# Attention and two gated layers on one core: the late probabilities are turned by VectorE and a way through DRAM

**Profiler page.** One profiled execution on the slowest core, in us unless ns is written; L12 is line 12 of the kernel. 1 busy time (PEld: TensorE's weight loads), 2 busy tenths in 40 slices (PEclk: granted clock), 3 DMA queues, 4 the chain that ended last, 5 costly groups with the idle time before them and its releaser, 6 DMA issues.

```text
span 965.0 us, 19544 instructions
## 1 busy us (share of the span) xinstructions
PE 925.8 (96%) x7688; PEld 709.1 (73%) x7688; DVE 651.3 (67%) x1391; ACT 602.4 (62%) x1189; POOL 89.6 (9%) x103
## 2 busy tenths in 40 slices
PE   6788897899999999999999999999999999999997
PEld 5577776677777777777777777777777777787664
DVE  5699869888866766666666676666766756673432
ACT  3797778777665666666666666656666655654443
POOL 1511411100000000000000000000000000000000
PEclk9899999999999999999999999999999999999999
DMA  9992521212110111011111111011101000000000
GB/s 261 299 296 70 137 54 36 53 48 67 36 34 23 23 15 28 29 23 14 24 33 23 15 22 34 23 15 25 34 2 34 4 23 1 3 12 12 1 23 22
DMA packets 96890, 46.65 MB, mean 48 GB/s; under 512 B 62176, under 2 KB 92960, under 8 KB 96800
## 3 DMA queue, kind: packets, MB, share of 16 engines
q1 hardware_dynamic: 96512, 45.41, 18.2%
q10 hardware_dynamic: 288, 0.00, 0.0%
HBM read 40.64 MB, written 4.72 MB: 47 GB/s over the span
## 4 chain that ended last, share of the span: by engine, by line
PE 81%; DVE 11%; issue 3%; DMA 2%; ACT 1%; SPq 1%; POOL 0%; DVEq 0%; ACTq 0%; POOLq 0%
PE psum L721 18%; PE psum L723 17%; PE psum L722 17%; PE psum L819 6%; PE psum L821 6%; PE psum L820 6%; PE psum L698 3%; DVE w_lo L1208 3%; PE psum L651 3%; PE psum L677 2%; DVE temps L1259 2%; DVE temps L1252 2%; DMA temps<-moe_w_in 1%; DVE score L1171 1%; PE psum L611 1%
## 5 line engine op out<-in xcount | busy, mean ns | idle before, releaser
L721 PE MATMUL psum<-x_hi,w_hi 128*128 128x256 f16 x576 | 158.7, 275 | 2.8 <-DVE x_lo L1192 2.5
L721 PE MATMUL psum<-g,w_hi 128*128 128x256 f16 x576 | 157.5, 273 | 3.5 <-issue 2.6
L722 PE MATMUL psum<-x_lo,w_hi 128*128 128x256 f16 x576 | 158.1, 274 | 0.0
L723 PE MATMUL psum<-x_hi,w_lo 128*128 128x256 f16 x576 | 158.0, 274 | 0.0
L721 PE MATMUL psum<-late,w_hi 128*128 128x256 f16 x576 | 157.0, 273 | 0.8 <-DVE late L1323 0.8
L722 PE MATMUL psum<-g,w_hi 128*128 128x256 f16 x576 | 157.4, 273 | 0.0
L723 PE MATMUL psum<-g,w_lo 128*128 128x256 f16 x576 | 157.4, 273 | 0.0
L723 PE MATMUL psum<-late,w_lo 128*128 128x256 f16 x576 | 157.0, 273 | 0.0
L722 PE MATMUL psum<-late,w_hi 128*128 128x256 f16 x576 | 157.0, 273 | 0.0
L975 ACT ACTIVATE temps<-psum,small 128x512 f32<-128x512 f32 x72 | 49.3, 684 | 139.7 <-PE psum L723 139.7
L1171 DVE CUSTOM_DVE_ANT_0 score<-psum,rel 128x256 f32<-128x256 f32 (+1 forms) x134 | 47.7, 393 | 100.0 <-PE psum L651 80.7
(11 more groups left out here) (144 smaller groups left out, 1872.1 us busy)
## 6 DMA issues: line engine op xcount, KB each, us to landing
late<-moe_w_in SPq DMA_DIRECT2D x13, 512.0 KB, 5.5
v_in<-v SPq DMA_DIRECT2D x19, 256.0 KB, 2.9
q_in<-q SPq DMA_DIRECT2D x16, 256.0 KB, 3.1
k_in<-k SPq DMA_DIRECT2D x16, 256.0 KB, 3.7
out<-final SPq DMA_DIRECT2D x16, 256.0 KB, 2.0
late<-moe_w_out SPq DMA_DIRECT2D x7, 512.0 KB, 3.9
w_hi<-moe_w_out SPq DMA_DIRECT2D x6, 512.0 KB, 6.2
w_lo<-moe_w_out SPq DMA_DIRECT2D x6, 512.0 KB, 7.2
```

The costliest lines, as they stand in the source:

```text
L721: pe.matmul(out_ap, ws[0], ms[0], start=first, stop=False, skip_group_check=True)
L722: pe.matmul(out_ap, ws[0], ms[1], start=False, stop=False, skip_group_check=True)
L723: return pe.matmul(out_ap, ws[1], ms[0], start=False, stop=last, skip_group_check=True)
```

**Timings so far.**

| | before |
|---|---|
| median of 3 runs | 965.68 us (965.5 to 967.47) |
| the profiled execution | 966.79 us, span 965.0 us |
| PE busy | 925.8 us (96%) |
| DVE busy | 651.3 us (67%) |
| ACT busy | 602.4 us (62%) |
| POOL busy | 89.6 us (9%) |
| moved by DMA | 46.65 MB, mean 48 GB/s |
| chain that ended last | PE 81%, DVE 11%, issue 3%, DMA 2% |

**Task.**

```python
scores = scale * q @ k.T                     # (4, 8, 576, 64), window of 128 keys
attn = softmax(where(mask, scores + bias, -1e9))
x = (attn @ v) -> (2304, 512)
h = x @ w_in                                 # 512 -> 2048
g = (a0 + a1*h + a2*h*h + a3*h*h*h) / (1 + |b0|*|h| + |b1|*h*h + 1e-6)
y = g @ w_out                                # 2048 -> 512
h = y @ w_in2
out = elu(h) @ w_out2
```

**Change tried.** Units 23 to 71 (`turned_late`) are no longer turned by TensorE. VectorE transposes their probabilities in squares of 32 by 32 into what was the first of two probability buffers, SyncE stores the result in DRAM (256 KB) and loads it back in four transfers of 64 KB each, one for each group of 32 partitions, so that the squares change places; the value matmul reads its moving operand as four runs of 32 columns. The exponents of these units all go to the second buffer. ScalarE's copy from PSUM is gone for them, and so are some waits on PSUM banks. SyncE's order in a slot changes: the y peaks go out first, the rows come in, the even output store moves to the end of the slot, and two loads of values move by a slot.

```diff
@@ -33,6 +33,7 @@
 XR = 2
 PIECE = 1024
 VP = 768
+SQ, QUADS = 32, P // 32
 SCALE = D ** -0.5
 MASKED = -1e9
 MASK, EVEN = 0x7F800000, 0x7F000000
@@ -65,8 +66,13 @@
 
 
 
+
+
 def turned_late(u):
     return FIRST + u + 1 >= LATE
+
+
+DIRECT = sum(not turned_late(u) for u in range(UNITS))
 
 
 def valued_late(u):
@@ -222,6 +228,9 @@
         out_scale = [cols(1) for _ in range(2)]
         y_bound = cols(1)
         bounds = [cols(8) for _ in range(2)]
+        prob_rows = nc.dram_tensor("prob_rows", (2, P, 4 * P), fp32, kind="Internal").ap()
+        squares = prob[:, 0, :, :].rearrange("p h c -> p (h c)")
+        probT_squares = probT[:, :, :, :].rearrange("p h j c -> p (h j c)").rearrange("p (a m) -> p a m", a=QUADS)
         y_rows = nc.dram_tensor("y_rows", (TILES, P), fp32, kind="Internal").ap()
         y_all = final[:, 0:P]
         ones = final[:, 2 * P:4 * P]
@@ -237,8 +246,7 @@
 
             return ps_u2 if n < LATE and n % 2 else ps_u1
 
-        def turn_bank(u):
-            return (ps_b if turned_late(u) else ps_o[0]).rearrange("p (h j c) -> p h j c", h=2, j=2)
+        turn_bank = ps_o[0].rearrange("p (h j c) -> p h j c", h=2, j=2)
 
         def pv_bank(u):
             return ps_a[:, 2 * P:3 * P] if valued_late(u) else ps_o[1][:, 0:P]
@@ -262,6 +270,7 @@
         q_turned, k_turned, qT_ready, kT_ready = sem("q_turned"), sem("k_turned"), sem("qT_ready"), sem("kT_ready")
         scored, biased, expd, recips = sem("scored"), sem("biased"), sem("expd"), sem("recips")
         probs_act = sem("probs_act")
+        squares_turned, rows_out, rows_back = sem("squares_turned"), sem("rows_out"), sem("rows_back")
         probs, pturned, pcopied, pv_done = sem("probs"), sem("pturned"), sem("pcopied"), sem("pv_done")
         x_high, x_ready = sem("x_high"), sem("x_ready")
         x_scaled = sem("x_scaled")
@@ -334,6 +343,18 @@
         def epoch(g):
             return 0 if g < QB else 1
 
+        def prob_of(u):
+            return prob[:, 1 if turned_late(u) else u % 2]
+
+        def chunk(g, j):
+
+            return (own(g) // P + len(places(g)) - 1 - j) % 2
+
+        def turned(g, h, j, mine):
+
+            c = 2 * h + chunk(g, j)
+            return probT_squares[:, mine, c * SQ:(c + 1) * SQ]
+
         def score_of(u):
 
             return score_too if u % 2 and FIRST + u < 0 else score
@@ -418,9 +439,25 @@
                 sp.wait_ge(w_lowed, lows_done(*([(3, 7)] + AGAIN)[AGAIN.index(key)]))
                 load_piece(w, n, again)
 
-            def bounce_y(i):
+            def rows_to_dram(u):
+                sp.wait_ge(squares_turned, u - DIRECT + 1)
+                if u >= DIRECT + 2:
+                    sp.wait_ge(rows_back, 16 * QUADS * (u - DIRECT - 1))
+                sp.dma_start(prob_rows[u % 2], squares).then_inc(rows_out, 16)
+
+            def rows_from_dram(u):
+
+                sp.wait_ge(rows_out, 16 * (u - DIRECT + 1))
+                sp.wait_ge(pv_done, u)
+                left = prob_rows[u % 2].rearrange("(a c) (b m) -> b c a m", a=QUADS, b=QUADS)
+                for b in range(QUADS):
+                    sp.dma_start(probT_squares[b * SQ:(b + 1) * SQ], left[b]).then_inc(rows_back, 16)
+
+            def peaks_to_dram(i):
                 sp.wait_ge(y_peaked, i + 1)
                 sp.dma_start(y_rows[i].rearrange("(p o) -> p o", o=1), y_part[:, i % 2:i % 2 + 1]).then_inc(y_out, 16)
+
+            def peaks_from_dram(i):
                 sp.wait_ge(y_out, 16 * (i + 1))
                 if i >= 2:
                     sp.wait_ge(stored, 16 * 2 * (i - 1))
@@ -454,15 +491,21 @@
             load_v(2)
             load_qk(2)
             for s in range(FIRST, LAST + 3):
+                u = s - FIRST
+                bouncing = (s - Y_BOUNCE) % FS == 0 and 0 <= (s - Y_BOUNCE) // FS < TILES - 1
+                if s == LATE:
+                    rows_to_dram(DIRECT)
+                if bouncing:
+                    peaks_to_dram((s - Y_BOUNCE) // FS)
+                if DIRECT < u <= UNITS:
+                    rows_from_dram(u - 1)
                 for key in AGAIN:
                     if SPLIT_AT[lows_done(*key) - 1] == s + 1:
                         load_piece_again(key)
-                if (s - U2 - FS) % FS == 0 and 0 <= (s - U2 - FS) // FS < TILES:
-                    store((s - U2 - FS) // FS, 0)
+                if bouncing:
+                    peaks_from_dram((s - Y_BOUNCE) // FS)
                 if (s - U2 - FS - 1) % FS == 0 and 0 <= (s - U2 - FS - 1) // FS < TILES:
                     store((s - U2 - FS - 1) // FS, 1)
-                if (s - Y_BOUNCE) % FS == 0 and 0 <= (s - Y_BOUNCE) // FS < TILES - 1:
-                    bounce_y((s - Y_BOUNCE) // FS)
                 for n in ((4, 5), (6,), (7,))[s] if 0 <= s < 3 else ():
                     sp.wait_ge(w_lowed, lows_done(0, n - 4))
                     load_piece(2, n, raw[2, n])
@@ -473,9 +516,9 @@
                 for g in range(3, BLOCKS):
                     if FIRST + 4 * g - 5 == s:
                         load_qk(g)
-                    if g <= FULL and FIRST + 4 * g - 4 == s:
+                    if g <= FULL and FIRST + 4 * g - (4 if FIRST + 4 * g - 3 <= LATE else 3) == s:
                         load_v(g)
-                    if g >= FULL and FIRST + 4 * g == s:
+                    if g >= FULL and FIRST + 4 * g + 1 == s:
                         load_v_tail(g)
                 if s == FIRST + 4 * FULL - 1:
                     tail_distances()
@@ -493,6 +536,10 @@
                     sp.wait_ge(w_lowed, lows_done(1, 7))
                     for n in range(4):
                         load_piece(3, n, raw[3, n])
+                if DIRECT < u < UNITS:
+                    rows_to_dram(u)
+                if (s - U2 - FS) % FS == 0 and 0 <= (s - U2 - FS) // FS < TILES:
+                    store((s - U2 - FS) // FS, 0)
             sp.wait_ge(stored, 16 * (FULL + B))
 
         @block.gpsimd
@@ -508,7 +555,7 @@
 
             def normalise(u):
                 nk, _ = scores(u // 4)
-                unit, both = prob[:, u % 2, :, 0:nk], slice(2 * (u % 2), 2 * (u % 2) + 2)
+                unit, both = prob_of(u)[:, :, 0:nk], slice(2 * (u % 2), 2 * (u % 2) + 2)
                 pool.wait_ge(recips, u + 1)
                 pool.tensor_tensor(unit, unit, recip[:, both].unsqueeze(2).broadcast_to([P, 2, nk]),
                                    ALU.mult).then_inc(probs, 1)
@@ -641,8 +688,6 @@
                     pe.wait_ge(biased, u)
                 if 0 < u + FIRST <= LATE:
                     pe.wait_ge(top_done, sum(at < u + FIRST for at in TOP_AT))
-                if u >= 2 and turned_late(u - 2):
-                    pe.wait_ge(pcopied, u - 1)
                 if u >= 3 and valued_late(u - 3):
                     pe.wait_ge(x_ready, u - 2)
                 halves = [(slice(h * D, (h + 1) * D), (ps_a, ps_b)[h]) for h in range(2)]
@@ -667,21 +712,22 @@
                 wait_probs(pe, u)
                 if u >= 1:
                     pe.wait_ge(pcopied, u)
-                if turned_late(u) and u + 1 < UNITS:
-                    pe.wait_ge(biased, u + 2)
                 if u >= -FIRST:
                     pe.wait_ge(qT_ready, made[4])
                 for h in range(2):
                     for j in range(len(places(g))):
                         c0 = (own(g) + (len(places(g)) - 1 - j) * P) % (2 * P)
-                        last = pe.transpose(turn_bank(u)[:, h, j, :], prob[:, u % 2, h, c0:c0 + P], ident)
+                        last = pe.transpose(turn_bank[:, h, j, :], prob[:, u % 2, h, c0:c0 + P], ident)
                 last.then_inc(pturned, 1)
 
             def pv():
                 u = made[2]
                 made[2] += 1
                 g, p = divmod(u, 4)
-                pe.wait_ge(pcopied, u + 1)
+                if turned_late(u):
+                    pe.wait_ge(rows_back, 16 * QUADS * (u - DIRECT + 1))
+                else:
+                    pe.wait_ge(pcopied, u + 1)
                 if p == 0:
                     for slot in ([g % RING] if g < FULL else range(RING)):
                         pe.wait_ge(v_loaded[slot], 16 * loads(slot, g))
@@ -695,12 +741,13 @@
                     for h in range(2):
                         c, to = (2 * p + h) * D, pv_bank(u)[h * D:(h + 1) * D]
                         if slot is not None:
-                            last = pe.matmul(to[:, 0:P], v_in[:, slot, c:c + D], probT[:, h, j, :],
+                            parts = turned(g, h, j, slice(0, QUADS)) if turned_late(u) else probT[:, h, j, :]
+                            last = pe.matmul(to[:, 0:P], v_in[:, slot, c:c + D], parts,
                                              start=j == len(seen) - 1, stop=j == 0, skip_group_check=g >= FULL)
                             continue
                         for i in range(2):
-                            mine = slice(i * TAIL, (i + 1) * TAIL)
```

(41 more changed lines are left out.)

**Forecast.** TensorE was taken to bound the kernel from slot 14 on; 180 transposes at 0.108 us leave its queue, the added work being expected to fit elsewhere, so 965.7 - 19.4 gives 946.5 us, with a range of 943.5 to 952.

**Outcome.** Faster: a run takes 1.5% less time than it did.

The changed kernel takes 951.3 us (median of 4 runs, 950.72 to 952.75) against 965.91 us before on the same chip: ratio 0.9852, 95% interval 0.984 to 0.9864, or 14.6 us less.

What follows compares the result with a forecast made beforehand.

Steps and rivals of the forecast that it cites:

- The main cause: From slot 14 on TensorE bounds the kernel, busy 99.93 of 100 us; what leaves its queue there shortens the time.
- the sum: Transposes taken off TensorE in 49 units: 180 x 0.108 = 19.4 us saved.
- The price of one transpose: On TensorE around one turn: matmul starts 0.54 us apart against 0.11, so four transposes cost 0.43 us, 0.108 each.
- The work added: One VectorE transpose of 128x512 per unit, some 0.7 us, beside a VectorE gap of 0.58 us; ScalarE's dependent result has slack.
- the way through DRAM: 256 KB out in 2.0 us and back in 2.9 us, before the value matmul two slots later; some 5 us stay free.
- ScalarE's copies out of PSUM: ScalarE's copy for the turned units goes too, off the path; no saving was counted for it.
- The step that was too large: From slot 14 on, all 19.4 us leaving TensorE's queue shorten the time, as long as nothing else becomes the last wait.
- the rival: Output-copy experiment: VectorE as a whole is late, the wait moves to denominator or polynomial, nothing won, 951.3 us; no chance given.
- this kind of loss: Returning pieces, or a store or weight load ahead in SyncE's queue, delay squares: 0.8 us in 49 slots, 985 us; slower 0.05.
- One short stall: In slot 14, where the pipeline changes over, one short stall at most; no size given.

**Why the prediction was right, and where its sum was too large.**

**The main cause.** The changed kernel is 14.6 us faster (951.3 against 965.9 us) because TensorE, which had been busy for 99.9% of the time in the middle of the kernel (400 to 500 us), no longer makes the 180 transposes of 49 units. The forecast was 946.5 us, with 943.5 to 952 as its range, and named this cause; the measured time lies 0.7 us inside the upper end. The proof is one kernel that kept the whole change and gave TensorE 180 idle transposes in the old places: its 42 slots from 18 to 59 lasted 519.39 us in sum, where the kernel before has 519.31 and the changed one 504.33. It took 970.8 us in all, 19.5 more than the changed kernel. That this comes so close to the 19.4 us of the sum is partly luck: slot 60 was 1.3 us longer in it than in the changed kernel, which about makes up for the 1.7 us that the turns hide again at the output copies.

**The price of one transpose was right.** The forecast took the cost from the starts of the matmuls around a turn, 0.54 us apart in place of 0.11, so 0.43 us for four and 19.4 us for 180, and not from their records of 0.27 us, which would have promised 180 x 0.27 = 49 us. An ordinary slot became 0.43 us shorter (12.21 to 11.78), one with two transposes 0.21. The Trainium skill, page "TensorE: Matmul & The Clock Gate", section "Part 4: PE-mode transpose", gives a 128x128 bf16 transpose in a kernel about 275 ns; the records of the float32 transposes here, 273 ns, agree with it, but they overlap, and what one transpose takes from the queue here is 108 ns.

**The work added was free, as forecast.** VectorE's transpose took 0.70 us (0.7 estimated); that engine went from 66.4 to 74.0 us in 100, in gaps it had, and apart from the changeover named below no wait of TensorE grew by it. The Trainium skill, page "VectorE: DVE Perf Modes", section "The three transpose paths", says that this engine transposes only blocks of 32 by 32; this kernel's program works with such blocks, and no run tried another size. Hence the way through DRAM, which cost 2.1 us out (2.0 forecast from another transfer of 256 KB) and 3.3 us back (2.9 forecast), four loads of 2.0 us issued one behind the other. In most slots this left room to spare: loads issued from 705.7 to 707.4 us had landed at 710.6 and were used by the value matmul at 716.9. In one slot of 49 the room was 0.4 us, since the store of the squares had taken 9.2 us there: the loads landed at 248.7 us, and the value matmul began at 249.0. TensorE's list of waits has none for the squares themselves. ScalarE's copies out of PSUM, which the change also takes away, were off the path: without them and with the idle transposes the slots were as long as before.

**The step that was too large** was that every turn that leaves is won in full. 19.4 us were summed and 14.6 measured, 4.8 less. A slot is one step of the kernel's pipeline, 12 us long, and holds one unit's turn. In the traces the slots 15 to 62 are 13.9 us shorter, where their turns are worth 19.0, and three places hold the difference: 1.7 + 2.9 + 0.7 = 5.3 us. (Ahead of slot 14 the changed kernel's trace is another 1.9 us shorter; but its variants, which do the same there, differ by up to 1.8 us among themselves, so this is not put down to the change.)

- *Output copies, 1.7 us.* In five slots TensorE waits for VectorE to empty a PSUM bank. That copy begins 5.52 us behind the score matmuls in both kernels, because it stands behind ScalarE's and VectorE's pass over the slot's up-projection; the turn had covered just this time (in the two slots with two transposes not wholly, there 0.24 us were already waited for). The slots gave nothing: three missed 0.43 us and two 0.22. With the copy moved ahead of that pass, these five slots and two more that had the wait already became 0.45 us shorter each, so this is shown. That VectorE might be late because of the transposes, the rival, is refuted by the equal 5.52 us.
- *Tail values, 2.9 us, once, in slot 60.* The change puts the loads of the last block's values (the tail values) behind the store of the y peaks (128 maxima of the first layer's output, 512 bytes) in SyncE's queue, and SyncE waits for that store, which takes 8.5 us, before it issues the loads. The prediction named this kind of loss, something in front in the one queue, but looked for it at the squares and in every slot; it hit another transfer, once. Putting the loads ahead of the peaks brought slot 60 from 14.9 to 13.2 us, where 12.0 would be its full worth. So 1.7 us are shown to be the order, and 1.2 us are open.
- *Changeover, 0.7 us.* Slots 15 to 17 gave 0.59 us and not 1.3. One short stall was forecast there; the traces show TensorE waiting 0.9 us for VectorE's polynomial in slot 14, behind two 1.28 us passes and the new transpose, where it had waited 0.25 us before. No run took this apart.

With the output copy early and SyncE's wait for the peaks behind the loads, the kernel was 18.4 us faster than the kernel before on the same chip; with the store of the peaks behind the loads as well, 19.5 us, where the turns are worth 19.4: nothing of size is left to a contention in every slot. That the second figure meets the sum is again partly luck. It includes 1.4 us of output copies that the kernel before waited for too (0.46 in two slots, 0.24 in two); 1.5 us are still lost in slot 60 and 0.7 at the changeover, and its trace shows 18.6 us from slot 15 on.

**What stays open** is why, with the loads put ahead of the peaks, the last tail load needed 8.4 us although it was issued 0.7 us before them. It landed with them. In the kernel before, the last load stood as far ahead of the peaks and took 3.7 us, without squares in front of it. The Trainium skill, page "DMA: Bandwidth & Descriptors", section "Queues, rings and completion order", says that completion does not follow the order of issue. The trace of the changed kernel agrees: a load of squares issued at 717.7 us landed at 721.9, ahead of the peaks, which were issued at 715.0 and landed at 723.5. This does not say what held the last load up, and no run had the peaks on another queue or in another shape.

**What to carry to other kernels.**

Price an operation on a full engine by the distance between the starts of its neighbours, with and without it, and not by its record. Then look in each kind of slot, the rare ones too, for a wait that ended just as the engine arrived: it takes back what is removed in front of it, here 0.43 us at a time. When a reordered queue contains a wait, list what comes to stand behind it, once-only loads included.

**What was not expected of the hardware.**

The store of the y peaks, 128 elements of 4 bytes, takes 6.8 to 8.2 us in the kernel before and up to 8.5 us after, and while it is under way other transfers of the queue are slow. The four 64 KB loads of squares took 2.1 us in the median in a slot without it and 6.0 us in the slot with it, as the list of transfers shows between 705 and 714 us and between 717 and 726 us of the kernel after:

```profile
probT<-prob_rows SPq DMA_DIRECT2D x4, 64.0 KB, 2.1
```

```profile
probT<-prob_rows SPq DMA_DIRECT2D x4, 64.0 KB, 6.0
```

With the peaks moved behind the loads in this slot, the same four took 1.8 to 2.0 us, so it is the peaks that slow them. A transfer issued ahead of the peaks can be caught too, though not always: the 256 KB store of squares, issued 1.1 us ahead of them, took 9.2 us in slot 19 and 2.0 us in slot 59.

The second surprise is what one wait can cost. After an idle time of TensorE of 3.3 us in one kernel (the output copy moved) and 2.4 us in another (the idle transposes), the granted clock was at 0.50, the lower of its two levels (1.2 GHz), for some 3 us, and slot 60 grew to 16.9 and 16.2 us; after 2.9 us in the changed kernel and 1.2 to 1.8 us in the four others it stayed at 1.00.
